# The last product of the second phase: one plain float32 matmul in place of three on split operands

## What was changed

The last product is one plain float32 matmul for each block, on `m` and `w2` as they are. ScalarE's 54 copies of `m` stay but write plain float32 and no rounded values; VectorE's 54 subtractions (`split_m`) go; the 6 blocks of `w2` are loaded to their place by DMA, with no split on GpSimd. TensorE waits for the copy (`m_done`) and for the load (`w2_loaded`). Two unnamed tiles fill the memory of the parts that fall away.

```diff
-        m_hi = sb("m_hi", [P, MB, TOK], F32R, into=ph2)
-        m_lo = sb("m_lo", [P, MB, TOK], F32R, into=ph2)
-        w2_hi = sb("w2_hi", [P, MB, TOK], F32R, into=ph2)
-        w2_lo = sb("w2_lo", [P, MB, TOK], F32R, into=ph2)
+        m_sb = sb("m_sb", [P, MB, TOK], into=ph2)
+        sb("fill_m", [P, MB, TOK], into=ph2)
+        w2_sb = sb("w2_sb", [P, MB, TOK], into=ph2)
+        sb("fill_w", [P, MB, TOK], into=ph2)
...
-        for i in range(MB):
-            blocks.append((w_out2[i], w2_hi[:, i], w2_lo[:, i], prod_done[0], 4))
...
-                        for i in range(N1 + RAW, len(blocks)):
-                            load_weights(i)
+                        for i in range(MB):
+                            sp.dma_start(w2_sb[:, i], w_out2[i]).then_inc(w2_loaded, 16)
...
+            def whole(ps, w, x, start, stop):
+
+                return pe.matmul(ps, w, x, start=start, stop=stop)
...
                     if t == 0:
-                        pe.wait_ge(weight_split, N1 + MB)
+                        pe.wait_ge(w2_loaded, 16 * MB)
                     for m in range(MB):
                         if pair[0] == 0:
-                            pe.wait_ge(m_split, MB * t + m + 1)
+                            pe.wait_ge(m_done, MB * t + m + 1)
                         for b in pair:
                             tok = slice(P * b, P * b + P)
-                            mm = product(out_ps[b], m_hi[:, m, tok], m_lo[:, m, tok],
-                                         w2_hi[:, m], w2_lo[:, m], m == 0, m == MB - 1)
+                            mm = whole(out_ps[b], m_sb[:, m, tok], w2_sb[:, m], m == 0, m == MB - 1)
...
-                    mm = product(ps[:, 0:HALF], m_hi[:, m, tok], m_lo[:, m, tok],
-                                 w2_hi[:, m, cols], w2_lo[:, m, cols], m == 0, m == MB - 1)
+                    mm = whole(ps[:, 0:HALF], m_sb[:, m, tok], w2_sb[:, m, cols], m == 0, m == MB - 1)
...
-                nc.scalar.copy(m_hi[:, m], best[p % 2][:, m % 2]).then_inc(m_hi_done, 1)
+                nc.scalar.copy(m_sb[:, m], best[p % 2][:, m % 2]).then_inc(m_done, 1)
...
-            def split_m(t, m):
-                dve.wait_ge(m_hi_done, MB * t + m + 1)
-                nc.vector.tensor_tensor(m_lo[:, m], best[m // 2 % 2][:, m % 2], m_hi[:, m].bitcast(F32),
-                                        ALU.subtract).then_inc(m_split, 1)
```

More of the change, by code:

```diff
@@ L227, in build @@
         left_maxed = sem("left_maxed")
-        m_hi_done = sem("m_hi_done")
-        m_split = sem("m_split")
+        m_done = sem("m_done")
+        w2_loaded = sem("w2_loaded")
         out_ready = sem("out_ready")
@@ L232, in build @@
         out_stored = [sem(f"out_stored{i}") for i in range(2)]
-        in_block = [(w_in[f], win_hi[:, f], win_lo[:, f], None, 0) for f in range(FB)]
-        out_block = [(w_out[f], wout_hi[:, f], wout_lo[:, f], None, 0) for f in range(FB)]
+        in_block = [(w_in[f], win_hi[:, f], win_lo[:, f]) for f in range(FB)]
+        out_block = [(w_out[f], wout_hi[:, f], wout_lo[:, f]) for f in range(FB)]
         blocks = in_block[0:2]
@@ L416, in _ @@
             store_y(NT - 1, range(KT - 1))
-            for i in range(N1, N1 + RAW):
-                load_weights(i)
             for t in range(NT):
@@ L450, in _ @@
                 .then_inc(ident_made, 1)
-            for i, (_, hi, lo, freed, count) in enumerate(blocks):
-                if count:
-                    pool.wait_ge(freed, count)
+            for i, (_, hi, lo) in enumerate(blocks):
                 if i == 1:
@@ L1139, in quad @@
                     if p == 2:
-                        dve.wait_ge(m_hi_done, MB * t + 2)
+                        dve.wait_ge(m_done, MB * t + 2)
                     elif t > 0:
-                        dve.wait_ge(m_hi_done, MB * (t - 1) + (6, 4)[p])
+                        dve.wait_ge(m_done, MB * (t - 1) + (6, 4)[p])
                 else:
@@ L1163, in quad @@
                     nc.vector.tensor_tensor(lower, lower, right[:], ALU.max).then_inc(c22_maxed, 1)
-                if j == 0 and q_ > 0:
-                    split_m(t, 2 * p - 2)
-                    split_m(t, 2 * p - 1)
             split_g(NT - 1, FB - 1)
@@ L1178, in _ @@
                 max_c21(t, QUADS - 1)
-                split_m(t, MB - 2)
-                split_m(t, MB - 1)
                 if t < NT - 1:
```

## What the kernel has to compute

```python
def reference(**kwargs):
    ...
    x = attention(q, k, v)                     # 4608 tokens x 512, in chunks of 64
    h = x @ w_in                               # 512 -> 2048
    g = maximum(h, 0) + log1p(exp(-abs(h)))
    y = g @ w_out                              # 2048 -> 512, end of the first phase
    h = maximum(maximum(y @ w1, y @ w2), y @ w3)   # 512 -> 768, second phase
    return h @ w_out2                          # 768 -> 512, the last product
```

## Where the time went without the edit

| | |
|---|---|
| time, median of 3 runs | 1398.59 us (1397.83 to 1400.72) |
| the profiled execution: time, span | 1397.03 us, 1395.2 us |
| TensorE matmuls (PE) busy | 1378.4 us (99%), 9860 records |
| TensorE weight loads (PEld) busy | 1200.2 us (86%), 9860 records |
| VectorE (DVE), ScalarE (ACT), GpSimd (POOL) busy | 960.2, 735.6, 86.0 us |
| granted TensorE clock, mean | 1.0 of full speed (2.4 GHz) |
| chain of waits that ended last | PE 93%, DVE 4%, ACT 2% |

### One profiled run, no edit

How to read it: one execution, slowest core, us unless ns; L and a number is a source line. 1 busy time by engine, 2 the same in 40 slices (tenths; PEclk the granted TensorE clock), 3 DMA queues, 4 the chain that set the end, 5 groups by cost and what they waited for, 6 DMA issues and landing times.

```text
span 1395.2 us, 25630 instructions
## 1 busy us (share of the span) xinstructions
PE 1378.4 (99%) x9860; PEld 1200.2 (86%) x9860; DVE 960.2 (69%) x1727; ACT 735.6 (53%) x1411; POOL 86.0 (6%) x82
## 2 busy tenths in 40 slices
PE   6999999999999999999999999999999999999999
PEld 5778888888888888888888888999999999999998
DVE  6787888888878888888887666745445464554633
ACT  5566565656565656565656665433443443334432
POOL 5860000000000000000000000300000000000000
PEclk9999999999999999999999999999999999999999
DMA  6522122112131221221211438744536354454532
GB/s 229 157 76 84 61 69 84 54 60 93 46 107 61 69 84 54 72 81 61 92 46 38 146 119 290 262 148 140 194 124 205 124 172 162 156 178 140 167 129 91
DMA packets 89834, 164.74 MB, mean 118 GB/s; under 512 B 9968, under 2 KB 10224, under 8 KB 89712
## 3 DMA queue, kind: packets, MB, share of 16 engines
q1 hardware_dynamic: 89424, 162.57, 34.9%
q10 hardware_dynamic: 288, 0.52, 0.1%
HBM read 127.66 MB, written 35.39 MB: 117 GB/s over the span
## 4 chain that ended last, share of the span: by engine, by line
PE 93%; DVE 4%; ACT 2%; issue 0%; DMA 0%
PE pair L468 21%; PE pair L469 21%; PE pair L470 21%; PE pair L576 9%; PE pair L578 9%; PE pair L579 9%; PE pair L521 1%; DVE gsum L1086 1%; PE pair L486 1%; DVE expo L1081 1%; DVE gsum L1089 1%; DVE probs L958 0%; ACT expo L790 0%; ACT gsum L795 0%; ACT g_hi L743 0%
## 5 line engine op out<-in xcount | busy, mean ns | idle before, releaser
L576 PE MATMUL pair<-t_hi,res_win 128*128 128x256 f32 x882 | 243.7, 276 | 0.0
L579 PE MATMUL pair<-t_lo,res_win 128*128 128x256 f32 x882 | 243.6, 276 | 0.0
L578 PE MATMUL pair<-t_hi,res_win 128*128 128x256 f32 x882 | 243.6, 276 | 0.0
L468 PE MATMUL pair<-x_hi,win_hi 128*128 128x512 f32 x576 | 228.7, 397 | 2.0 <-DVE gsum L1089 2.0
L468 PE MATMUL pair<-g_hi,wout_hi 128*128 128x512 f32 x576 | 224.5, 390 | 2.1 <-DVE g_lo L985 2.1
L470 PE MATMUL pair<-x_lo,win_hi 128*128 128x512 f32 x576 | 224.6, 390 | 0.0
L469 PE MATMUL pair<-x_hi,win_lo 128*128 128x512 f32 x576 | 224.5, 390 | 0.0
L469 PE MATMUL pair<-g_hi,wout_lo 128*128 128x512 f32 x576 | 224.1, 389 | 0.0
L470 PE MATMUL pair<-g_lo,wout_hi 128*128 128x512 f32 x576 | 224.1, 389 | 0.0
L743 ACT CAST g_hi<-gsum 128x512 fp32r<-128x512 f32 x144 | 89.4, 621 | 232.1 <-DVE gsum L1089 232.1
L576 PEld LDWEIGHTS pair<-t_hi,res_win 128*128 128x128 f32 x882 | 165.6, 188 | 0.5
(11 more groups left out here) (114 smaller groups left out, 2303.6 us busy)
## 6 DMA issues: line engine op xcount, KB each, us to landing
res_win<-w_scratch SPq DMA_DIRECT2D x273, 256.0 KB, 3.4
w_scratch<-combo SPq DMA_DIRECT2D x63, 256.0 KB, 2.0
y_scratch<-stage SPq DMA_DIRECT2D x36, 256.0 KB, 2.3
y_raw<-y_scratch SPq DMA_DIRECT2D x36, 256.0 KB, 3.7
out_dram<-stage SPq DMA_DIRECT2D x35, 256.0 KB, 2.0
q_sb<-q_dram SPq DMA_DIRECT2D x34, 256.0 KB, 2.9
v_sb<-v_dram SPq DMA_DIRECT2D x34, 256.0 KB, 3.6
k_sb<-k_dram SPq DMA_DIRECT2D x32, 256.0 KB, 3.2
```

Of the source, the lines that this page charges most:

```text
L468: pe.matmul(ps, w_hi, x_hi_, start=start, stop=False)
L576: pe.matmul(ps, hi, t_hi[:, i, kt], start=opens and kt == 0, stop=False, skip_group_check=True)
L578: pe.matmul(ps, lo, t_hi[:, i, kt], start=False, stop=False, skip_group_check=True)
L579: mm = pe.matmul(ps, hi, t_lo[:, i, kt], start=False, stop=kt == 1, skip_group_check=True)
```

## Forecast, written ahead of the run

The prediction took TensorE, busy 99% of the span, to bound the kernel. Each of 216 products would cost 0.20 to 0.23 us more, 43 to 50 us unhidden, giving 1444 us, range 1434 to 1456.

## Timing with the edit

The edit cost 3.8% of the run time.

The kernel after takes 1451.45 us (median of 4 runs, 1449.89 to 1452.78) against 1398.72 us: the ratio is 1.0375, 95% interval 1.0357 to 1.0392, so the change costs 52.7 us. Its profiled execution took 1451.67 us with a span of 1449.9 us.

What follows compares the result with a forecast made beforehand.

Steps and rivals of the forecast that it cites:

- TensorE's occupancy is what counts: Whole kernel, last product: TensorE busy 99% of the span, 0.0 us idle before its matmuls; 54 subtractions and six splits given nothing.
- passes: Last product: each plain float32 matmul done as two passes, about 0.86 ns per column each, twice the split matmuls' 0.44 ns.
- The price of a plain product: Last product: one plain float32 matmul of 512 columns takes 0.88 to 0.91 us, against about 0.68 us for a triple.
- bursts of small matmuls: First phase: 16 matmuls in 0.51 to 0.58 us, 2 ns per column with switching, said to agree with the price.
- the term of 43 to 50 us: Last product, all tiles: 0.20 to 0.23 us more per product, times 216, adds 43 to 50 us.
- Nothing hides it: Last product on TensorE: the added 43 to 50 us was to show in full in the kernel's time.
- The way to the other side: Last product: a plain matmul of 512 columns at about 0.47 us, kernel near 1353 us; faster by over 0.2% had chance 0.05.

## Review

### Why the prediction was right in direction and range, and what its sum missed

The predicted time was 1444 us, range 1434 to 1456; measured were 1451.45 us. The main cause of the measured outcome is the price of the plain float32 matmul on an engine that has next to no idle time there: it leaves two records of 0.429 us each for 512 columns, 0.859 us in all, where three float32r matmuls took 0.68 us, and 216 products (twelve halves counted as six) make 37.8 us of it. With the plain matmul alone put into the kernel before, all splits kept, the kernel took 1446.04 us against 1400.31 (in that trace 8.8 us of this were long steps in the quads, told below); with VectorE's 54 subtractions alone taken out it took 1401.09 us, no measurable difference.

Point by point:

- That TensorE's occupancy is what counts, and that the subtractions and splits are off its path: right. VectorE and GpSimd lost 47 us of busy time, and no gain from it can be seen.
- That a plain matmul leaves two records, each at about twice the time of a split one (0.429 against 0.227 us): right. The prediction called them passes. The Trainium skill, "FP8 and Floating Point Precision", section "TensorE Precision Notes", says that true FP32 takes four passes through the array. The traces here show two records for each product; at the granted clock of 2.4 GHz the 0.429 us of one are 1030 cycles, two for each of 512 columns, so four passes fit the time if each record holds two; no run here shows whether it does.
- The price of a plain product, 0.88 to 0.91 us: mis-sized. It measured 0.859 us. The lower figure is eight times a step of 0.11 us for 128 columns, read with two digits from transposes; their starts are 0.108 us apart, which gives 0.87. For the upper figure the prediction gives no working: its bursts of small matmuls, at 2 ns per column, would have given 1.0 us, with their switching in it. So the term of 43 to 50 us is 37.8.
- "Nothing hides it", with the rest of the kernel taken as unchanged: the step that failed. The 3402 matmuls of the quads (the half-size products ahead of each last product), which the diff leaves as they are, took 13.0 us more; 12.1 us are 2730 more steps of 0.118 us instead of 0.113. A further 3.8 us came in the first phase of the execution that was profiled. The two errors have opposite signs, and that the time lies so near the forecast is luck: the product's 37.8 us alone would have made 1436.5 us, just inside the range.
- The way to the other side, 1353 us if a plain matmul took 0.47 us (a price given without working): not so, by the 0.859 us.

Why the quads lengthened is shown in part. The step is not tied to the kind of matmul: tiles behind a plain product ran at the short step (178 and 179 matmuls in 20 us), and tiles with no plain product ran at the long one (172). What the product changes is where the next tile begins: in the four traces with the plain product each of 32 tiles began at the step at which the tile before it had ended, 5 of them at the short one; in the four with three split matmuls all 32 began at the long one, though 21 followed a tile that had ended short. A wait of a few tens of nanoseconds can set it for the rest of a tile: with two products of the second quad exchanged in the kernel before, a wait in which one matmul came 0.05 us late in each tile took the kernel from 1399.17 to 1410.02 us. In the kernel before, the first quad of every tile begins with the long step, and its wait for ScalarE's copy ends in the short one. The timelines of TensorE there, before and then after:

```profile
919.79 0.28 PE L579 MATMUL pair<-t_lo,res_qkv 128*128 128x256 f32 x1
919.90 0.31 PE L576 MATMUL pair<-t_hi,res_qkv 128*128 128x256 f32 x1
920.05 0.28 PE L578 MATMUL pair<-t_hi,res_qkv 128*128 128x256 f32 x1
...
920.64 0.28 PE L576 MATMUL pair<-t_hi,res_qkv 128*128 128x256 f32 x1
920.75 0.28 PE L578 MATMUL pair<-t_hi,res_qkv 128*128 128x256 f32 x1
```
```profile
928.75 0.28 PE L577 MATMUL pair<-t_lo,res_qkv 128*128 128x256 f32 x1
928.87 0.30 PE L574 MATMUL pair<-t_hi,res_qkv 128*128 128x256 f32 x1
929.01 0.28 PE L576 MATMUL pair<-t_hi,res_qkv 128*128 128x256 f32 x1
...
929.59 0.29 PE L574 MATMUL pair<-t_hi,res_qkv 128*128 128x256 f32 x1
929.72 0.28 PE L576 MATMUL pair<-t_hi,res_qkv 128*128 128x256 f32 x1
```

Both have a wait at 919.90 and 928.87 us (a step of 0.15 and 0.14 us): ScalarE's copy that this product needs ended at 919.77 and 928.73 us, some 50 ns ahead of its first weight load. In the kernel after the wait is some 4 ns shorter; the steps behind it come down to 0.113 us, but the next product, 0.72 us later, waits once more (a step of 0.13 us, behind a copy that ended at 929.44 us); behind that second wait the step is long for the rest of the tile. That this is what the 12.1 us come from is read from the starts. It was not shown by taking it away: two attempts to turn the kernel after back to the short step, each by an exchange of two products in the second quad that was meant to add one wait, gave 1446.48 and 1450.00 us instead of about 1440, because the first exchange brought a second wait that made the step long again in most tiles, and in the other the new wait, with a first step of 0.144 to 0.145 us, left the long step as it was. What in the engine makes the two steps stays open.

### What to carry to other kernels

On an engine that is busy 99% of the span, count records and the step from start to start, not instructions: one plain float32 matmul was dearer than three float32r matmuls by 0.18 us for 512 columns, and work saved on the engines off the path bought nothing that could be measured. Where a row of equal matmuls runs at a step that the clock does not explain, count them in equal stretches of the trace; a shift of 4% in untouched code can come from a wait of some 50 ns far ahead, so a small difference between two versions of such a kernel need not come from what was edited.

### What the runs showed of the hardware that was not expected

- The same matmuls (128 x 128 stationary, 256 columns, each with its weight load) run back to back at one of two steps, 0.113 or 0.118 us, at a granted clock of 1.0, and inside a tile keep it for up to hundreds of matmuls until a wait comes. Over all eight traces (the first step of a wait is the step from the record that was held up to the next one), each of 31 waits met at the short step with a first step of 0.164 to 0.167 us left the long one; each of 44 met at the long step with 0.146 to 0.149 us was followed by the short one; of 51 met at the long step with 0.140 to 0.145 us, 37 were at the long step a dozen matmuls later, 13 of these behind a second wait six matmuls on.
- Behind a last product of plain float32 matmuls the step of the tile before carries over (32 of 32 tiles); behind one of three split matmuls each the next tile begins at the long step (32 of 32).
- A record of a plain float32 matmul costs less than two float32r matmuls of the same size: 0.429 against 2 x 0.227 us for 512 columns.
- The change of kind has a price only in place, not in sum: the first split matmul behind a plain product starts 0.03 us after the product's last record, and its own step is 0.52 us. Together that is 0.55 us, as much as a plain record and a long split step in a row (0.429 and 0.118).
